# Attention's mix in one group on TensorE, and tile 3's scores ahead of the next step's tile 0

**Trace summary.** How to read it: one execution, slowest core, us unless ns; L and a number is a source line. 1 busy time by engine, 2 the same in 40 slices (tenths; PEclk the granted TensorE clock), 3 DMA queues, 4 the chain that set the end, 5 groups by cost and what they waited for, 6 DMA issues and landing times. The chain is left out here.

```text
span 1119.1 us, 22115 instructions
## 1 busy us (share of the span) xinstructions
PE 1095.9 (98%) x7392; PEld 970.4 (87%) x7393; DVE 768.2 (69%) x1409; ACT 609.5 (54%) x1445; POOL 360.6 (32%) x361
## 2 busy tenths in 40 slices
PE   8999999999889999999999999999999999999997
PEld 7666667666689999999999899999999999999997
DVE  7788888888785655565557875575579674673762
ACT  6878778788765646565555742341344443441431
POOL 6987888878420011001105112010002002000002
PEclk9999999999999999999999999999999999999999
DMA  4465645544257776787676341331331334331312
GB/s 128 116 185 176 188 141 160 169 134 115 71 151 196 201 194 189 193 211 192 186 193 178 102 132 49 108 111 52 106 100 42 114 105 148 112 101 53 111 37 99
DMA packets 207780, 149.66 MB, mean 134 GB/s; under 512 B 12446, under 2 KB 203550, under 8 KB 207718
## 3 DMA queue, kind: packets, MB, share of 16 engines
q1 hardware_dynamic: 203910, 133.80, 43.1%
q0 software_dynamic: 3568, 14.82, 4.2%
q10 hardware_dynamic: 240, 0.23, 0.1%
HBM read 128.29 MB, written 20.53 MB: 133 GB/s over the span
## 5 line engine op out<-in xcount | busy, mean ns | idle before, releaser
L2172 PE MATMUL qb<-BH,l_WH 128*128 128x448 f32 x504 | 185.4, 368 | 0.6 <-DVE quads L1981 0.6
L2174 PE MATMUL qb<-BH,l_WL 128*128 128x448 f32 x504 | 185.2, 368 | 0.0
L2173 PE MATMUL qb<-BL,l_WH 128*128 128x448 f32 x504 | 185.2, 368 | 0.0
L1877 ACT ACTIVATE l_WH<-stream 128x384 fp32r<-128x384 f32 x209 | 100.6, 515 | 127.0 <-PE ob L2195 102.4
L2113 POOL TENSOR_TENSOR quads<-quads 128x448 f32<-128x448 f32 x24 | 30.6, 1276 | 381.2 <-DVE quads L1981 381.2
L1981 DVE TENSOR_TENSOR quads<-qb,quads 128x448 f32<-128x448 f32 x168 | 100.2, 620 | 67.1 <-PE qb L2174 66.5
L1977 DVE TENSOR_TENSOR l_WL<-stream,l_WH 128x384 fp32r<-128x384 f32 x209 | 121.7, 601 | 20.4 <-ACT l_WH L1877 20.4
L855 ACT ACTIVATE PR<-sc,negmax 112x448 f32<-112x448 f32 x192 | 121.1, 645 | 13.8 <-DVE negmax L564 12.5
L1711 PE MATMUL yb<-HH,W2H 128*128 128x256 f32 (+1 forms) x384 | 112.9, 294 | 0.4 <-DVE W2L L1651 0.4
L2193 PE MATMUL ob<-l_WH,GH 128*128 128x384 f32 x336 | 112.5, 335 | 0.4 <-DVE Y L2061 0.4
L1711 PE MATMUL hb<-XH,W1H 128*128 128x256 f32 (+1 forms) x384 | 110.0, 286 | 2.4 <-DVE W1L L1590 1.4
(11 more groups left out here) (277 smaller groups left out, 2531.4 us busy)
## 6 DMA issues: line engine op xcount, KB each, us to landing
raw<-in_moe_w_dram SPq DMA_DIRECT2D x68, 384.0 KB, 5.0
stream<-in_moe_w_dram SPq DMA_DIRECT2D x48, 512.0 KB, 4.5
stream<-w_sums SPq DMA_DIRECT2D x92, 192.0 KB, 2.4
w_sums<-Sb SPq DMA_DIRECT2D x12, 768.0 KB, 6.3
stream<-in_moe_w_out_dram SPq DMA_DIRECT2D x48, 192.0 KB, 2.4
stream<-in_moe_w_val_dram SPq DMA_DIRECT2D x36, 192.0 KB, 2.7
stream<-in_moe_w_gate_dram SPq DMA_DIRECT2D x33, 192.0 KB, 2.6
raw<-in_q_dram SPq DMA_DIRECT2D x24, 224.0 KB, 3.3
```

Of the source, the lines that this page charges most:

```text
L2172: nc.tensor.matmul(bank, wh, bh, start=(k == 0), stop=False)
L2173: nc.tensor.matmul(bank, wh, bl, start=False, stop=False)
L2174: mm = nc.tensor.matmul(bank, wl, bh, start=False, stop=(k == 2))
```

**Starting point.**

| what | value |
|---|---|
| median of three runs | 1121.07 us |
| the profiled execution, and its span | 1120.62 us, 1119.1 us |
| PE, DVE, ACT, POOL busy over the span | 98%, 69%, 54%, 32% |
| granted TensorE clock in every slice | 0.9 or more of full speed |
| a row maximum (L564) on DVE, mean | 1083 ns |
| an exp (L855) on ACT, mean | 645 ns and 215 ns for its sum's readout |
| sums (L575), low part (L632), copy (L583) on DVE, means | 677, 684, 615 ns |
| the power (L455), a product (L331), squares (L442) on POOL, means | 2910, 1043, 1040 ns |
| a weight sum (L1300 and three more) on POOL, mean | 1005 ns |

**Task.**

```python
# q, k, v: (4, 12, 448, 64) float32
q_n, k_n = rmsnorm(q, g_q), rmsnorm(k, g_k)
scores = q_n @ k_n.transpose(0, 1, 3, 2) / np.sqrt(64)
scores = scores - scores.max(-1, keepdims=True)
attn = np.exp(scores)
attn = attn / (attn.sum(-1, keepdims=True) + 1e-9)
x = attn @ v                       # per head, then rows of 12*64 per token
...
x = moe(x)                         # expert = argmax of x/|x| . emb/|emb|
out = gated_layer(x)
```

**Patch.** On TensorE the four parts of a mix stand in one group in the step two after the pair's scores, behind tile 0's scores; tile 3's scores close a step, so that the next step's tile 0 follows them. The turns of tile 1's probabilities go to the next step, the turn of q is made two pairs ahead in place of one, and tiles 1 and 2 have their scores one behind the other. The turns of head a and head b are separate functions. ScalarE's and VectorE's lists are put in a matching order, some waits are added, and V is loaded one step later. After the last step the turn of tile 1 and the first two mix parts are made outside of it.

```diff
@@ -410,7 +410,7 @@
                         load_corners(sp, (step + 1) % GROUPS, w_l2, c.raw0, c.raw0_in)

             for n in range(-2, PAIRS):
-                load_v(0, n + 1)
+                load_v(0, n)
                 load_qk(0, n + 4)
                 write_x(n - 2)
                 first_weights(n - 4)
@@ -600,6 +600,7 @@
                 if there(it, n):
                     p, s = 2 * it + n, n % 2
                     dve.wait_ge(routed, p + 1)
+                    dve.wait_ge(den_step, 2 * p + 2)
                     over = rden[:, s, :, :].unsqueeze(3).to_broadcast([P, 2, NT, E])
                     nc.vector.tensor_tensor(LP[:, heads_of(it, n), :].rearrange("p h (t e) -> p h t e", e=E),
                                             tqk[0:P, S:S + 2 * NT * E].rearrange("p (t h e) -> p h t e", h=2, e=E), over,
@@ -620,6 +621,7 @@
                     dve.wait_ge(exped, 8 * p + 8)
                     if there(it, n - 2):
                         dve.wait_ge(routed_out, p - 1)
+                        dve.wait_ge(x_ready, p - 1)
                     nc.vector.tensor_scalar(rden[:, s, :, :], den[:, s, :, :], 1e-9, None, ALU.add).then_inc(den_step, 1)
                     dve.wait_ge(den_step, 2 * p + 1)
                     nc.vector.reciprocal(rden[:, s, :, :], rden[:, s, :, :]).then_inc(den_step, 1)
@@ -649,21 +651,40 @@
                 if isinstance(it, int) and n == 0:
                     first_maxima()
                     return
+                at = n if isinstance(it, int) else None
+                if at in (-1, 1):
+                    row_max(it, n, 0)
+                    row_max(it, n, 1)
+                    low(it, n + 1, 0, QL, QH, q_lo, q_hi)
+                    b_copy(it, n - 1, 3)
+                    if n > -1:
+                        sums(it, n + 2, 0)
+                        sums(it, n + 2, 1)
+                    row_max(it, n, 2)
+                    low(it, n + 1, 1, KL, KH, k_lo, k_hi)
+                    row_max(it, n, 3)
+                    over_den(it, n - 1)
+                    return
+                sums(it, n + 2, 0)
                 row_max(it, n, 0)
+                sums(it, n + 2, 1)
+                low(it, n + 1, 0, QL, QH, q_lo, q_hi)
+                if at != PAIRS:
+                    b_copy(it, n - 1, 1)
+                low(it, n + 1, 1, KL, KH, k_lo, k_hi)
                 row_max(it, n, 1)
-                low(it, n + 1, 0, QL, QH, q_lo, q_hi)
+                row_max(it, n, 2)
+                if at != PAIRS:
+                    logits(it, n - 2)
                 b_copy(it, n - 1, 3)
-                if n > -1:
-                    sums(it, n + 2, 0)
-                    sums(it, n + 2, 1)
-                low(it, n + 1, 1, KL, KH, k_lo, k_hi)
-                row_max(it, n, 2)
                 x_rows_out(it, n - 2)
-                row_max(it, n, 3)
-                logits(it, n - 2)
-                b_copy(it, n, 1)
+                if at == PAIRS:
+                    logits(it, n - 2)
                 over_den(it, n - 1)
                 pair_squares(it, n - 3)
+                row_max(it, n, 3)
+                if at == PAIRS - 1:
+                    b_copy(it, n, 1)

             def emb_scale():

@@ -844,17 +865,21 @@

         @block.scalar
         def _(act):
-            def exp(it, n, j):
+            def exp_head(it, n, j, h):

                 if there(it, n):
                     p, s = 2 * it + n, n % 2
                     act.wait_ge(maxed, 4 * p + j + 1)
                     if j == 0 and there(it, n - 2):
                         act.wait_ge(den_step, 2 * p - 2)
-                    for h in range(2):
-                        nc.scalar.activation(PR[:, h, j, :], sc[j % 2][0:P, h, 0:S], ACT.Exp,
-                                             bias=negmax[:, s, j, h:h + 1],
-                                             accum_out=den[:, s, h, j:j + 1]).then_inc(exped, 1)
+                    nc.scalar.activation(PR[:, h, j, :], sc[j % 2][0:P, h, 0:S], ACT.Exp,
+                                         bias=negmax[:, s, j, h:h + 1],
+                                         accum_out=den[:, s, h, j:j + 1]).then_inc(exped, 1)
+
+            def exp(it, n, j):
+
+                for h in range(2):
+                    exp_head(it, n, j, h)

             def a_copy(it, n, j):

...
@@ -871,7 +896,10 @@
             def high(it, n, i, HI, done, turned):

                 if there(it, n):
-                    act.wait_ge(turned, 2 * it + n + 1)
+                    p = 2 * it + n
+                    act.wait_ge(turned, p + 1)
+                    if there(it, n - 2):
+                        act.wait_ge(scored, 4 * p - 4)
                     nc.scalar.activation(HI[:, n % 2, :], turn_bank(it, n, i)[:, 0:S], ACT.Copy, scale=gains[:, i:i + 1]).then_inc(done, 1)

             def out_T(it, n):
@@ -881,6 +909,7 @@
                     act.wait_ge(mixed, p + 1)
                     if there(it, n - 1):
                         act.wait_ge(routed, p)
+                        act.wait_ge(row_turned, p)
                     nc.scalar.activation(oT[:, :], mix_bank(it, n)[:, 0:S], ACT.Copy).then_inc(oT_out, 1)

             def first_exps():
@@ -898,19 +927,37 @@
                 if isinstance(it, int) and n == 0:
                     first_exps()
                     return
-                a_copy(it, n - 1, 2)
-                b_copy(it, n - 1, 2)
-                high(it, n + 1, 0, QH, q_hi, q_turned)
-                exp(it, n, 0)
-                a_copy(it, n - 1, 3)
-                exp(it, n, 1)
-                high(it, n + 1, 1, KH, k_hi, k_turned)
-                out_T(it, n - 2)
+                at = n if isinstance(it, int) else None
+                if at == -1:
+                    high(it, n + 1, 0, QH, q_hi, q_turned)
+                    high(it, n + 1, 1, KH, k_hi, k_turned)
+                    return
+                if at == 1:
+                    a_copy(it, n - 1, 2)
+                    b_copy(it, n - 1, 2)
+                    high(it, n + 1, 0, QH, q_hi, q_turned)
+                    exp(it, n, 0)
+                    a_copy(it, n - 1, 3)
+                    exp(it, n, 1)
+                    high(it, n + 1, 1, KH, k_hi, k_turned)
+                else:
+                    exp_head(it, n, 0, 0)
+                    a_copy(it, n - 1, 1)
+                    exp_head(it, n, 0, 1)
+                    high(it, n + 1, 1, KH, k_hi, k_turned)
+                    a_copy(it, n - 1, 2)
+                    if at != PAIRS:
+                        out_T(it, n - 2)
+                    b_copy(it, n - 1, 2)
+                    a_copy(it, n - 1, 3)
+                    exp(it, n, 1)
+                exp(it, n, 2)
+                b_copy(it, n, 0)
+                high(it, n + 2, 0, QH, q_hi, q_turned)
+                exp(it, n, 3)
                 a_copy(it, n, 0)
-                b_copy(it, n, 0)
-                exp(it, n, 2)
-                a_copy(it, n, 1)
-                exp(it, n, 3)
+                if at == PAIRS:
+                    out_T(it, n - 2)

             act.dma_start(raw[:, 0, 1, :, :], k_h[heads_of(0, 0), :, :].rearrange("h p x -> p h x")).then_inc(first_in[1], 16)
             act.wait_ge(fixed, 5)
...
@@ -1058,6 +1105,12 @@
                     cols = slice(i * P, (i + 1) * P)
                     last = nc.tensor.transpose(tpa[0:P, cols], PR[:, 0, j, cols], c.ident[0:P, 0:P])
                 last.then_inc(a_turned, 1)
+
+            def turn_b(it, n, j):
+
+                if not there(it, n):
+                    return
+                p = 2 * it + n
                 pe.wait_ge(exped, 8 * p + 2 * j + 2)
                 if j % 2:
                     pe.wait_ge(b_out_act, 2 * p + j // 2 + 1)
@@ -1067,6 +1120,11 @@
                     cols = slice(i * P, (i + 1) * P)
                     last = nc.tensor.transpose(tpb[0:P, cols], PR[:, 1, j, cols], c.ident[0:P, 0:P])
                 last.then_inc(b_turned, 1)
+
+            def turn_probs(it, n, j):
+
+                turn_a(it, n, j)
+                turn_b(it, n, j)

             def mix(it, n, i):

@@ -1107,6 +1165,7 @@
                 if not there(it, n):
                     return
                 p = 2 * it + n
+                pe.wait_ge(oT_out, p + 1)
                 if not there(it, n - 1):
                     pe.wait_ge(enT_ready, 2)
                 if there(it, n + 3):
@@ -1129,33 +1188,52 @@
                 last.then_inc(emb_turned, 1)

             def step(it, n):
-                if isinstance(it, int) and n == 0:
+                at = n if isinstance(it, int) else None
+                if at == -1:
+                    turn(it, n + 1, 0)
+                    turn(it, n + 1, 1)
+                    return
+                if at == 0:
                     keep_busy(tpb, 12)
-                scores(it, n, 0)
-                if isinstance(it, int) and n == 1:
-                    keep_busy(tqk, 7)
-                scores(it, n, 1)
```

(61 more changed lines are left out.)

**After the run.** The edit cost 1.1% of the run time.

The changed kernel took 1133.39 us (median of four runs, 1133.04 to 1134.5) where the kernel before took 1120.71 us: a ratio of 1.0114, with a 95% interval of 1.0099 to 1.0129. It is 12.7 us slower. The profiled execution took 1133.04 us, with a span of 1131.6 us.

A forecast was written before the change was run, and what follows sets the result against it. The prediction took TensorE as the limit in the steady attention steps. About 0.28 us saved a step, 6 us over 21 steps, with half given back, led from 1120.71 us to 1118.0 us, range 1109 to 1129.

The forecast's parts named there:

- Fewer edges, 0.28 us a step: TensorE's steady step: changes between kinds of work fall from seven to five, saving about 0.28 us a step, 6 us over 21.
- the price of leaving a mix: TensorE, two-part mix: 1.66 us against 1.52 us for four slots, so leaving the group costs some 0.14 us.
- The other edge that went: TensorE, transpose group ahead of the mix: it takes 0.52 us instead of 0.43, 0.09 us more.
- Half of it given back through GpSimd: Steady steps: half of the 6 us saved is given back, against three loops with little slack.
- GpSimd's late norm in every second step: Steady steps: q transposes two pairs ahead come 0.1 to 0.7 us late in every second step.
- VectorE's loop: Steady steps, from tile 3's row maximum to the next one: about 11.4 us, no less than TensorE's new step.
- GpSimd's slack of 2.8 us in every second step: Steady steps: GpSimd waits 2.8 us for VectorE's sums every second step and for nothing else.
- the way to a slower kernel: Steady steps: late q transposes stall TensorE 1.5 us every second step, 0.75 us a step against 0.28 saved; near 1131 us.

The follow-up runs named there:

- the mended kernel: Changed kernel with pair 3's q turn back in step 2, last step's copies ahead of tile 3's exps, and the row maximum first in step 2: 1125.94 us.

**Why the prediction was wrong.**

The forecast was 1118.0 us, 3 us faster, and the kernel came out 12.7 us slower, at 1133.4 us.

**Main cause.** The new order makes TensorE wait once at either end of attention, and each wait is followed by a stretch at half clock. At the start the turn of q two pairs ahead asks for a norm that GpSimd has not made: TensorE stands for 5.7 us, and its next work, at a granted clock of 0.50, takes 2.8 us longer. At the end the turn of the last pair's tile 1 waits 3.2 us for a ScalarE copy that was put behind two exps, and the work behind it, again at 0.50, takes about 2.7 us longer (6.04 us for what took 3.35 before). TensorE's other waits in the opening are 0.6 us less than before, so the two ends cost 7.9 and 5.9 us, against 1.7 us that the steady steps gave back: 12.1 us, where the kernel lags by 11.8 us when the 23rd pair's mix is copied. (Counted by the start times of these copies, the opening lost 7.6 us and the last two steps 0.5 and 5.4 us.) Moving that copy ahead of the exps in the last step alone gave 5.1 us back. That GpSimd paces the opening rests on two runs: with two other waits on the way taken out, weight sums of 8 columns in place of 384 in step 0 gave 2.6 us (1125.9 to 1123.4 us), and the same edit gave nothing (1.0004 of its time) in the kernel before. The first gain is only just clear of the noise; the trace bears it out, with a wait of 0.6 us for the norm of pair 4 in place of 1.7 and no half clock behind it.

**Fewer edges, 0.28 us a step: right, and a little high.** The prediction expected TensorE to lose time at each change between kinds of work, and the new order has five such edges in a step where the old one had seven. It put the two at 0.28 us, twice the price of leaving a mix. The first steady steps after the change are 11.48 us long instead of 11.72, so 0.24 us. Most of this is the mix: where nothing holds up the turn behind it, one group takes 3.16 us (in 11 of 19 steps, and in every step once GpSimd's weight sums were small), where two halves took 1.66 and 1.65. That is 0.15 us, the price that the prediction had read for leaving a mix.

```profile
283.66 3.23 PE L1146 MATMUL av<-PT,V 112*64 112x448 f32 x16
286.82 0.59 PE L1106 MATMUL tpa<-ident,PR 112*112 112x112 f32 x4
```

The other edge that went is one from turns to other work, which the prediction had read as 0.09 us. The two together are 0.23 us, so its own rows gave the measured saving better than its sum did.

**Half of it given back through GpSimd: right in kind, a little low.** The prediction expected GpSimd's late norm in every second step, and some loss in VectorE's loop. The trace shows late norms of up to 0.6 us about every fourth step, and a step of 11.64 us on average, with steps of 12.0 and 11.67 us in turn among those of 11.5. With GpSimd's weight sums made small from step 4 on, every steady step took 11.48 us with TensorE busy throughout; VectorE's loop, put at 11.4 us, limits nothing above that. Net, 1.7 us of gain over 19 steps, where 3 us over 21 were forecast.

**The step that failed.** The sum was "about 0.28 us a step, 6 us over 21 steady steps", less half, and that was taken for the whole. The first steps and the last were not added up, though the diff treats them apart and though GpSimd's slack of 2.8 us in every second step had been read from steps in which its list was already running level. In the opening there is no such slack: GpSimd is busy for 20.89 of the 23 us from 22 to 45 us before the change, and the norm of pair 3 ends at 34.5 us whatever TensorE does, while the new order asks for it at 28.9 us. The late norm was named as the way to a slower kernel, at 1131 us, but as 1.5 us in every second step; it came as 5.7 us once. That the time ended near those 1131 us is chance: the steady steps, where that loss was to come, got faster.

**The clock had no term.** A wait was priced at its length. Here 5.7 us of waiting cost 8.5 us and 3.2 us cost 5.9 us. The Trainium skill, in "TensorE: Matmul & The Clock Gate", part 1 (the clock gate), says that an idle array falls to 1.2 GHz and comes back to 2.4 GHz only after activity; the trace agrees, with a granted clock of 0.50 both in the last 3.8 us of the long wait and in the busy 4.1 us behind it.

**What stays open.** With the turn of pair 3's q moved back to step 2, the last step's copies ahead of the exps, the row maximum of tile 0 first on VectorE in step 2, and small weight sums in step 0, the kernel is still 2.8 us above the one before. By its trace 2.4 us of that are there by 52 us (the second copy of a mix comes 0.2 us sooner than before, but 2.6 us more of TensorE's work stand behind it); the waits that are left in that part are 0.5 to 1.1 us each on several engines, and none was taken away alone. In the changed kernel about 0.7 us more are lost behind attention, where the clock is lower than before (0.83 against 1.00 from 320 to 340 us). What makes it fall there was not tried, and 0.7 us is less than single executions differ there: from the 23rd copy to the end it took 824.1 us in the kernel before, 825.5 us in the same kernel with small sums in step 0, and 823.5 to 827.0 us in the others.

**What to carry to other kernels.**

A reordering of a software pipeline is three changes: the steady step, the filling and the draining; add up each from its own rows. When an operand is asked for a step earlier, find in the opening when its producer has it, since slack in the steady state says nothing about that; and in the last step ask of every operation that was put behind another what used to fill the time between them. Price a wait of some microseconds on TensorE at its length and half to nearly once again, for the half clock behind it (8.5 us for 5.7, 5.9 us for 3.2), and expect this surcharge to differ between executions of one kernel. The Trainium skill says in "Perfetto Trace Analysis" (Optimization Strategy) that the most contended engine can change over time within one kernel; this case agrees, as TensorE limits the steady steps (177.00 of 177.00 us before) and GpSimd the opening (21.71 of 23.00 us from 22 to 45 us in the mended kernel).

**What the runs showed that was not expected.**

The half clock outlasts the wait: after 5.7 us of idle TensorE the granted clock was 0.50 for the next 4.1 us of full work, and after 3.2 us it was 0.50 for the 5.6 us from 297.6 to 303.2 us. A wait of 1.7 us was enough to bring the mean clock of the next 5 us to 0.66, in the run with the row maximum first.

How long the half clock lasts is not fixed by the wait. With the turn of pair 3's q in step 2, TensorE waits 2.3 and 1.8 us one behind the other near 40 us. In one execution (the last step as changed) the clock was still 0.50 from 45 to 50 us, in another (the last step mended, the opening the same) it was 1.00 there, and TensorE got through 29 against 48 matmuls in these 5 us:

```profile
45.00:50.00 5.00, 5.00 (x29) 5.00 (x28) 2.25 (x5) 3.01 (x9) 4.92 (x6) 0.50 0.32 93
```

```profile
45.00:50.00 5.00, 5.00 (x48) 4.30 (x48) 4.29 (x8) 4.08 (x11) 4.92 (x6) 1.00 0.35 106
```

The first came to its second copy of a mix 2.6 us later (58.10 against 55.47 us). It may be why most kernels with waits in the opening scatter by 2 to 7 us where the kernel before scatters by 1 to 3; the clock of the other executions was not read.

Taking one wait away in the opening moved the loss instead of removing it: a 5.7 us wait on the norm became waits of 2.3 and 1.8 us by way of VectorE's sums, and then one of 1.7 us on the norm of the next pair, while the time fell only from 1128.3 to 1127.0 to 1125.9 us (all with the end mended). All three lead to GpSimd's list.
